# Moving the weight splits, the late slot table and the ring's gathers within an attention and top-1 mixture-of-experts kernel

### What is the reference?

```python
logits = x @ w_gate
e_idx = np.argmax(logits, axis=1)
gate_w = probs[np.arange(N), e_idx]          # softmax of the logits
eom = 1.0 / (1.0 + np.exp(-(x @ w_output_gate)))
for e in range(E):
    mask = e_idx == e
    h = np.maximum(x[mask] @ w1[e], 0.0)     # 512 -> 1024
    ye = h @ w2[e]                           # 1024 -> 512
    out[mask] = gate_w[mask, None] * eom[mask, e, None] * ye
```

### What does the change do?

Four things are moved; no arithmetic is changed. In `scatter`, the gather into the slot that became free now follows the wait for the store, also for the last tiles, and POOL waits there for that gather. In a big expert's first tile, `high` and `low` of pieces 4 to 7 go from ahead of the relu to behind the hidden halves. In a small expert's first tile, ScalarE's `high` is done as 0, then 1 and 2, then 3 behind the result. In the opening tile 1, the late slot table is made ahead of the turning of the next rows, and VectorE reads it ahead of `next_rows`.

```diff
--- before.py
+++ after.py
@@ -711,17 +711,15 @@
 
             def scatter(t):
 
-                ahead = t - 1 + XR
-                if t > 0 and ahead < ES:
-                    gather(ahead, gathered)
                 pool.wait_ge(y_done, t + 2)
                 nc.gpsimd.indirect_dma_start(
                     out=out[:, :], out_offset=bass.IndirectOffsetOnAxis(ap=slot_tok_i[:, t:t + 1], axis=0),
                     in_=x_ring[:, t % XR, 0:DM], in_offset=None, bounds_check=N - 1, oob_is_err=False).then_inc(stored, 16)
-                if t > 0 and ahead < ES:
-                    pool.wait_ge(gathered, 16 * (ahead - EARLY_TILES - 1))
+                pool.wait_ge(stored, 16 * (t + 1))
+                if t + XR < ES:
+                    gather(t + XR, gathered)
+                    pool.wait_ge(gathered, 16 * (t + XR - EARLY_TILES - 1))
                     pool.sem_inc(x_ready, 1)
-                pool.wait_ge(stored, 16 * (t + 1))
 
             for t in range(N // P):
                 scatter(t)
@@ -889,16 +887,16 @@
                     if isinstance(t, int) and t < EARLY_TILES - 1:
                         opening(t)
                         return
-                    own = lambda *ks: [high(e, k) for k in ks] if first and e > 0 else None
-                    own(4, 5)
                     relu(t)
-                    own(6, 7)
                     next_high(t)
 
 
                     act.wait_ge(hid_turned, 2 * t + 2)
                     act.wait_ge(y_half, t)
                     nc.scalar.activation(halves(hid_hi[:, 0:4, :]), HIDDEN_HALVES[0], ACT.Copy).then_inc(hidT_hi, 1)
+                    if first and e > 0:
+                        high(e, 4)
+                        high(e, 5)
 
                     act.wait_ge(hidT_lo[0], t + 1)
                     act.wait_ge(y_mm, t)
@@ -906,14 +904,16 @@
                     result(t - 1, first and e > 0)
                     if first and e > 0:
                         act.sem_inc(small_free, 1)
+                        high(e, 6)
+                        high(e, 7)
 
                 def small_tile(t, first):
 
                     ahead = lambda *ks: [high(e + 1, k) for k in ks] if first and e < E - 1 else None
-                    ahead(0, 1)
+                    ahead(0)
                     act.wait_ge(hid_mm, 2 * t + 2)
                     nc.scalar.activation(hid[0:TL, 0:512], S3[0:TL, 0:512], ACT.Relu).then_inc(relu_act, 1)
-                    ahead(2, 3)
+                    ahead(1, 2)
                     next_high(t)
                     act.wait_ge(hid_turned, 2 * t + 2)
                     act.wait_ge(y_half, t)
@@ -921,6 +921,7 @@
                     act.wait_ge(y_mm, t)
                     nc.scalar.activation(hid_small[:, 4:8, :], TPB_ps[:, 1, 0:4 * TL], ACT.Copy).then_inc(hidT_hi, 1)
                     result(t - 1, not first)
+                    ahead(3)
 
                 return small_tile if small(e) else tile
 
@@ -1403,8 +1404,8 @@
                     elif t == 1:
                         first_parts(0, t)
                         second_relu(t)
+                        all_tokens()
                         next_rows(t)
-                        all_tokens()
                         first_parts(1, t)
                     else:
 
@@ -1419,14 +1420,16 @@
                     if isinstance(t, int):
                         opening(t)
                         return
-                    own = lambda *ks: [low(e, k) for k in ks] if first else None
                     next_rows_apart(t)
-                    own(4, 5, 6)
                     second_relu(t)
-                    own(7)
                     next_halves(t)
                     half_parts(0, t)
+                    if first:
+                        low(e, 4)
                     half_parts(1, t)
+                    if first:
+                        for k in (5, 6, 7):
+                            low(e, k)
 
                 def next_rows_apart(t):
                     wait(dve, xT_turned, t)
@@ -1838,11 +1841,11 @@
                     first_layer(t, 1, (2, 3))
                     if t == 0:
                         rank(LAST)
+                    else:
+                        late_table()
                     pe.wait_ge(gather_first[t + 1], 16)
                     turn_tile(x_ring[:, t + 1, :])
                     second_layer(t + 1, (0,), e)
-                    if t == 1:
-                        late_table()
                     turn_hidden(t, 1)
                     second_layer(t + 1, range(1, KF if t == 0 else 4), e)
 
```

### Where does the old version spend its time?

One profiled execution on the slowest core, in us unless ns is written; L12 is line 12 of the kernel. 1 busy time (PEld: TensorE's weight loads), 2 busy tenths in 40 slices (PEclk: granted clock), 3 DMA queues, 4 the chain that ended last, 5 costly groups with the idle time before them and its releaser, 6 DMA issues.

```text
span 455.3 us, 11613 instructions
## 1 busy us (share of the span) xinstructions
PE 443.9 (97%) x4276; PEld 331.2 (73%) x4276; DVE 278.3 (61%) x781; ACT 250.2 (55%) x601; POOL 197.7 (43%) x195
## 2 busy tenths in 40 slices
PE   8999999999999999999999999999999999999994
PEld 7677777767777667878888766778867788887552
DVE  5889888999999998972322367753337533332220
ACT  5889988999998776222222266742236422222232
POOL 7567776769899965313221122211113211111222
PEclk9999999999999999999999999999999999999998
DMA  7234433567633823519932157999311000000000
GB/s 238 81 113 138 139 112 107 173 209 230 207 106 108 288 64 84 174 60 375 399 145 71 47 166 258 345 400 398 113 48 47 14 28 13 23 23 23 25 19 17
DMA packets 44739, 64.08 MB, mean 141 GB/s; under 512 B 7054, under 2 KB 25998, under 8 KB 44688
## 3 DMA queue, kind: packets, MB, share of 16 engines
q1 hardware_dynamic: 40288, 53.81, 35.5%
q0 software_dynamic: 4400, 9.60, 6.2%
HBM read 57.32 MB, written 11.16 MB: 150 GB/s over the span
## 4 chain that ended last, share of the span: by engine, by line
PE 97%; issue 1%; DVE 1%; POOL 0%; ACTq 0%; ACT 0%; DVEq 0%; POOLq 0%
PE S L1532 33%; PE S L1715 15%; PE S L1716 14%; PE S L1717 14%; PE STK L1532 5%; PE TP_ps L1532 4%; PE TP_ps L1528 3%; PE TP_ps L1755 2%; PE STK L1750 2%; PE STK L1528 2%; PE S L1528 1%; DVE probs L1008 1%; PE TP_ps L1738 0%; PE S L1727 0%; POOL x_ring L638 0%
## 5 line engine op out<-in xcount | busy, mean ns | idle before, releaser
L771 ACT ACTIVATE probs<-probs,neg_max 128x128 f32<-128x128 f32 (+2 forms) x144 | 82.9, 582 | 5.9 <-DVE neg_max L1008 5.4
L638 POOL DMA_INDIRECT x_ring<-x_tokens,slot_tok_i x31 | 34.8, 1122 | 102.3 <-DMA out<-x_ring,slot_tok_i 79.5
L718 POOL DMA_INDIRECT out<-x_ring,slot_tok_i x24 | 24.5, 1021 | 110.9 <-ACT x_ring L863 83.3
L1532 PE MATMUL S<-k_pair,q_pair 64*128 64x256 f32 (+5 forms) x384 | 64.7, 442 | 0.1
L1715 PE MATMUL S<-w_hi0b,hid_hi 128*128 128x512 f32 x144 | 58.8, 408 | 0.9 <-issue 0.9
L1008 DVE CUSTOM_DVE_ANT_0 probs<-S,mask 128x128 f32<-128x128 f32 (+3 forms) x128 | 55.1, 486 | 5.7 <-PE S L1532 5.3
L1716 PE MATMUL S<-w_lo0b,hid_hi 128*128 128x512 f32 x144 | 56.3, 391 | 0.0
L1717 PE MATMUL S<-w_hi0b,hid_lo 128*128 128x512 f32 x144 | 56.1, 390 | 0.0
L1715 PE MATMUL S<-w_hi,x_hi 128*128 128x512 f32 x140 | 55.2, 395 | 0.0
L1717 PE MATMUL S<-w_hi,x_lo 128*128 128x512 f32 x140 | 54.6, 390 | 0.0
L1716 PE MATMUL S<-w_lo,x_hi 128*128 128x512 f32 x140 | 54.5, 389 | 0.0
(11 more groups left out here) (240 smaller groups left out, 891.2 us busy)
## 6 DMA issues: line engine op xcount, KB each, us to landing
w_small<-in_moe_w SPq DMA_DIRECT2D x8, 2048.0 KB, 15.8
w_raw<-in_moe_w SPq DMA_DIRECT2D x28, 512.0 KB, 5.5
q_pair<-in_qt SPq DMA_DIRECT2D x15, 288.0 KB, 2.9
k_pair<-in_kt SPq DMA_DIRECT2D x15, 288.0 KB, 3.4
v_nat<-in_v SPq DMA_DIRECT2D x16, 256.0 KB, 3.5
x_tokens<-x_out SPq DMA_DIRECT2D x16, 256.0 KB, 2.4
x_ring<-in_moe_w SPq DMA_DIRECT2D x2, 512.0 KB, 4.9
m_aug<-in_m_aug SPq DMA_DIRECT2D x1, 648.0 KB, 6.3
```

The source lines that it names most:

```text
L638: nc.gpsimd.indirect_dma_start(out=x_ring[:, t % XR, :], out_offset=None, in_=x_tokens[0:rows, :], in_offset=bass.IndirectOffsetOnAxis(ap= ...
L718: nc.gpsimd.indirect_dma_start(out=out[:, :], out_offset=bass.IndirectOffsetOnAxis(ap=slot_tok_i[:, t:t + 1], axis=0), in_=x_ring[:, t % X ...
L771: last = nc.scalar.activation(pr, pr, ACT.Exp, bias=neg_max[:, slot, h:h + 1], scale=-1.0, accum_out=sums[g % 2][:, at, 0:1])
L1532: mm = lambda dst, lhs, rhs, start, stop: T.matmul(dst, lhs, rhs, start=start, stop=stop, skip_group_check=True)
```

### How fast was the old version?

| what | value |
|---|---|
| time, median of 3 runs | 457.06 us (456.94 to 457.29) |
| the profiled execution, its own time | 457.06 us |
| its span in the trace | 455.3 us |
| PE busy | 443.9 us, 97% of the span |
| DVE busy, ACT busy, POOL busy | 61%, 55%, 43% |
| idle of PE in the trace from 130 us on, all releasers together | 3.6 us |
| `high`, one piece: L800, ACT | about 1.05 us |
| `low`, one piece: L1241, DVE | about 1.22 us |
| second half of hid_hi: L905, ACT | 0.60 us |
| result of a small tile: L851, ACT, two of them | 0.94 us |
| rows copied to x_cur: L1434, DVE | 0.43 us |
| lower half of a small tile's relu: L1443, DVE | 0.69 us |

### What was expected?

TensorE was taken to bound the experts' stage, hardly waiting there. Terms 4.1 + 2.8 + 4.0 - 0.3 gave +10.6 us, 467.6 us; the prediction was 467.4 us, range 463.5 to 470.0 us.

### Faster or slower?

The edit cost 2.7% of the run time.

The changed kernel takes 469.9 us (467.13 to 470.09, median of 4) against 457.0 us before in the same session: a ratio of 1.027, interval 1.023 to 1.031, so about 12.9 us slower. The profiled execution has a span of 467.9 us, 12.6 us more than the 455.3 us before.

What follows compares the result with a forecast made beforehand.

Steps and rivals of the forecast that it cites:

- Piece 3 at the hand-over: Small to big expert: ScalarE's high and VectorE's low part, made behind the result, delay TensorE 1.35 us, three times: +4.1 us.
- The turning behind a one-tile big expert: Small tile, once: VectorE's late low parts push the relu to 290.7 against TensorE's turning at 287.94: +2.8 us.
- Where big experts have several tiles: Big experts with several tiles: the next turning comes late enough, and nothing is lost.
- The end: End of the kernel: the last scatter's wait and one more gather behind the last store, together +4 us.
- A gather that nobody reads, behind the last store: End of the kernel: about 0.7 us to its start and 2.1 to 2.5 to land, about +3 us.
- The last scatter's wait for a gather to land: End of the kernel: the gather lands at least 2.1 us from its issue, about +1 us.
- The table: Opening: the late slot table fills part of TensorE's 0.9 us wait for hid_lo, about -0.3 us.
- The rival: Experiments' theory: GpSimd's chain slows the experts' stage; scatter's order put back would give a ratio under 1.005; no chance given.

Runs made afterwards that it cites:

- changed, once more: The changed kernel run again with no edit, as the measure for three others on the same chip: 469.55 us against 457.52 us, ratio 1.025.

### Why the prediction came close, and what it left out

**The outcome and its cause.** The kernel went from 457.0 to 469.9 us because three moves put work later on chains that had no slack, and none relieved a wait of weight. By the traces, 12.6 us of span are: 3.9 us in three waits of TensorE for the split of piece 3; 2.7 us in one wait for a relu that stands in VectorE's list behind the late splits; 1.6 us of half-speed products behind that wait; 4.7 us at the end on GpSimd; and 0.4 us won ahead of the small experts. (The profile gives the three waits 3.7 us of idle; 3.9 us is what the starts behind them moved.) With the splits of pieces 4 to 7 put back alone the kernel took 465.2 us, with the small tile's order put back alone 465.7 us, against 469.6 us for the changed kernel on the same chip. On another chip, where the kernel before took 457.0 us, it took 465.8 us with the scatter's order put back alone, and 457.2 us with all but the table's move put back.

**Piece 3 at the hand-over: right.** The prediction added one high part and one low part behind the result, 1.35 us, three times. (Its own terms, 272.94, 1.05 and 1.22, add up to 275.21 and not to 275.25, which makes it 1.32 us.) It was 1.31 us each. The clue was in the profile before: the low part of piece 3 ended at 273.84 us and TensorE began with it at 273.89 us. With the old order in the small expert's first tile put back alone, the three waits left the trace and 3.9 us left the time. That the second number is the three waits to a tenth of a us is luck: in that trace the attention, where nothing differs, was 1.2 us faster than in the changed kernel's, and the slow products behind the wait of 2.7 us cost 1.2 us more.

**The turning behind a one-tile big expert: right.** In the small tile behind such an expert, TensorE turns rows and hidden values once both halves of the relu are done. The prediction walked through the lists of ScalarE and VectorE and came to +2.8 us; it was +2.73 us. TensorE doesn't wait for the late pieces themselves, which come in time. It waits for what stands behind them in VectorE's list: x_cur, a low part of the next expert, and the relu. Where big experts have several tiles no such wait appeared, as foreseen. With the splits of pieces 4 to 7 put back ahead of the relu, the relu ended 0.7 us ahead of the turning and the wait was gone.

**The clock: left out.** The sum priced an idle stretch at its own length. But TensorE idled for 2.7 us at full clock (1.00, the level of 2.4 GHz), and in the 5.8 us behind it the granted clock was 0.71 on average: 0.50, the half level of 1.2 GHz, from 292.5 to 295.5 us, with products 0.42 us apart, and full again behind. It cost another 1.6 us. The kernel with ten products of no use put into this wait had the wait just as long and a DMA share just as high, but the clock stayed at 1.00 and the 1.6 us were gone from its trace. Three idle stretches of 1.2 us at the hand-overs brought no such fall. The Trainium skill, "TensorE: Matmul & The Clock Gate", part 1 on the clock gate, says that the throttled state is the default and that activity releases it; the filled wait agrees with that.

**The end: right in its parts, one too small.** A gather that nobody reads, behind the last store, was priced at 3 us and cost 2.98 us. The last scatter's wait for a gather to land was priced at 1 us and cost 1.73 us: the starts of gather and scatter stood 1.33 us apart before and 3.12 us after. This is the term that was too small. The prediction took the landing at 2.1 us from the issue and forgot the 0.8 us that pass from a landing to the start of the instruction behind it. The gather behind the last store costs its full time though it brings no data (80 packets more in the queue, the same 9.60 MB). The Trainium skill, "DMA: Bandwidth & Descriptors", on the anatomy of one DMA on the GpSimd path, has about 2.0 us for setup and completion whatever the size; the trace fits that, with a landing of 2.1 us. With the scatter's order put back alone, the last two scatters stood 4.77 us apart instead of 6.51 us, and the span ended 2.97 us behind the last one's start instead of 5.93 us.

**The table: right in kind.** A gain of 0.3 us was expected from making the late slot table inside a wait of TensorE for VectorE's hid_lo. The first small tile started 0.38 us earlier, of which 0.16 us were there already behind the attention (179.52 against 179.68 us), so the move gave about 0.2 us. The wait of 0.9 us for VectorE's hid_lo became one of 0.7 us for VectorE's r_lanes, so TensorE is held up by VectorE's list with the table as without it. With the table's move alone the time was 1.0007 of that before (0.999 to 1.002), too little to tell.

**The rival.** That GpSimd's longer chain starves the tiles was a fair reading of its 44.0 us of waiting for gathers. It wasn't so: rows wait in a ring of eight, and putting the scatter's order back left TensorE's waits at 3.6 and 2.7 us and shortened only the end, by 4.7 us in the trace. Its time alone, 465.8 us with an interval of 1.012 to 1.026, would have said less.

The terms of the sum were 4.1, 2.8, 4.0 and -0.3 us, 10.6 us. The trace has 3.9, 2.7, 4.7 and -0.4 us, and 1.6 us for the clock, which was no term at all. The forecast of 467.4 us was 2.5 us too low, mostly for the missing clock term, and the range, up to 470.0 us, held the 469.9 us by 0.1 us: that the median fell inside is partly luck, and one execution took 470.09 us.

### What carries over to other kernels?

Before work is moved back in an engine's list, look at what stands behind it in that list and who waits for that, and compare the consumer's start with the producer's end: 0.05 us between them means that every bit of delay is paid in full. In a loop that refills a ring, check what the last rounds do: a refill that nobody reads, and a wait for it, cost their full time once nothing is left to cover them. When a wait of the matmul engine grows (here to 2.7 us; behind waits of 1.2 us the clock stayed at 1.00), price the slow products behind it as well. And before a gain of a few us is credited to an edit, compare the traces at a point ahead of it: here one trace was 1.65 us late already in a part that no edit touches.

### What was not expected of the hardware?

An idle stretch of 2.7 us was followed by products at half clock in all four traces that had it unfilled, and in neither of the two in which the wait was filled or taken away. Ten products of no use kept the clock up at no cost in the wait.

How much the fall cost differed:

| kernel | wait ends at, us | clock at half level, us | turning to next big tile's first product, us |
|---|---|---|---|
| changed | 291.60 | 292.3 to 295.7 | 5.79 |
| changed, once more | 291.71 | 292.8 to 296.1 | 5.79 |
| scatter's order put back | 293.29 | 294.5 to 297.9 | 5.77 |
| order of the splits in the small tile put back | 289.18 | 288.6 to 295.4 | 6.97 |
| wait filled with products | 292.00 | none | 4.18 |

In the fourth row the clock fell still within the wait. So a wait of the same length cost 1.6 us or 2.8 us more behind it; what decides between them stays open. Whether the clock falls in every execution of a kernel is not shown either: the traces show one of each.

The spread of executions of one kernel stays open too. It went with the mean granted clock in the kernel with the scatter's order put back (462.49 us at 0.999, 468.8 us at 0.990).
